# Attention and mixing on one core: bits and picks in the score banks, turned blocks four to a bank

## What was changed

The bank m_ps is gone: bits and picks are uses of the two score banks, in the order tile 0, tile 1, bits, tile 2, tile 3, picks, tile 4, tile 5 of a head; both picks are made at once and read by two activations instead of four. The bank set free is a third one for turned blocks, and the blocks of all key blocks follow one another in these banks, four to a bank, so that an upper or lower half is 512 columns wide. The halves lie in a ring of 24 blocks. Values follow by key block: per step two, and one and three around the end of a group of three tiles. The upper halves of the weights move from VectorE to GpSimd. Semaphores follow (m_ps's two and exp_done become st_ready and st_free).

```diff
+BLOCKS = 4
+RING = 24
...
-        part_lo = at("part_lo", [P, 2, S], F32R)
+        part_lo = nc.alloc_sbuf_tensor_at("part_lo", [P, 2, S], F32R, offset=after_inputs)
...
-        turned_hi = at("turned_hi", [P, 3, S], F32R)
-        turned_lo = at("turned_lo", [P, 3, S], F32R)
+        turned_hi = at("turned_hi", [P, RING * P], F32R)
+        turned_lo = at("turned_lo", [P, RING * P], F32R)
...
-        turn = [psum(f"turn{n}", [P, 512]) for n in range(2)]
+        turn = [psum(f"turn{n}", [P, 512]) for n in range(3)]
         o_ps = psum("o_ps", [P, 512])
-        m_ps = psum("m_ps", [P, 512])
-        banks = [st[0][:, 0, :], st[0][:, 1, :], st[1][:, 0, :], st[1][:, 1, :], turn[0][:, :], turn[1][:, :], o_ps[:, :], m_ps[:, :]]
+        banks = [st[0][:, 0, :], st[0][:, 1, :], st[1][:, 0, :], st[1][:, 1, :], turn[0][:, :], turn[1][:, :], turn[2][:, :], o_ps[:, :]]
...
+        USES = T + 2
+
+        def tile_use(g):
+
+            h, t = divmod(g, T)
+            extra = 0 if h == n_heads - 1 else (t >= 2) + (t >= 4)
+            return 2 + USES * h + t + extra
+
+        def bits_use(h):
+            return 0 if h == 0 else 2 + USES * (h - 1) + 2
+
+        def codes_use(h):
+            return 1 if h == 0 else 2 + USES * (h - 1) + 5
+
+        def banks_of(u):
+            return range(6 * u // BLOCKS, (6 * u + 6) // BLOCKS)
...
+                if w == 0:
+                    pool.wait_ge(wa_loaded, 32)
+                pool.tensor_scalar(wa_hi[:, cols], wa_raw[:, cols], 1.0, 1.0, ALU.mult, ALU.mult).then_inc(wa_hi_done, 1)
...
             def bit_products(h):
 
-                b = h % 2
+                b, n = h % 2, bits_use(h)
                 pe.wait_ge(splits, SPLITS * h)
-                need(pe, misc_free, MISC_USES * h)
+                pe.wait_ge(st_free, n - 1)
                 for c in range(2):
                     cols = slice(c * HALF, (c + 1) * HALF)
-                    for n, (lhs, rhs) in enumerate(((z_w[:, 0, c, :], part_hi), (z_w[:, 0, c, :], part_lo), (z_w[:, 1, c, :], part_hi))):
-                        mm = pe.matmul(m_ps[:, 0:HALF], lhs, rhs[:, b, cols], start=(c == 0 and n == 0), stop=(c == 1 and n == 2))
-                mm.then_inc(misc_ready, 1)
-
-            def code_product(h, c):
-
-                pe.wait_ge(misc_free, MISC_USES * h + 1 + c)
-                pe.matmul(m_ps[:, 0:HALF], pick[:, c, :], bits[h % 2][:, :], start=True, stop=True).then_inc(misc_ready, 1)
+                    for i, (lhs, rhs) in enumerate(((z_w[:, 0, c, :], part_hi), (z_w[:, 0, c, :], part_lo), (z_w[:, 1, c, :], part_hi))):
+                        mm = pe.matmul(st[n % 2][:, 0, 0:HALF], lhs, rhs[:, b, cols], start=(c == 0 and i == 0), stop=(c == 1 and i == 2))
+                mm.then_inc(st_ready, 1)
+
+            def code_products(h):
+
+                n = codes_use(h)
+                pe.wait_ge(st_free, max(n - 1, bits_use(h) + 1))
+                for c in range(2):
+                    mm = pe.matmul(st[n % 2][:, c, 0:HALF], pick[:, c, :], bits[h % 2][:, :], start=True, stop=True)
+                mm.then_inc(st_ready, 1)
 
             def score_tile(g):
 
                 h, t = divmod(g, T)
-                b = h % 2
+                b, n = h % 2, tile_use(g)
                 rows = slice(t * P, (t + 1) * P)
                 if t == 0:
                     pe.wait_ge(placed[b], PLACED * (h // 2 + 1))
-                    pe.wait_ge(misc_free, MISC_USES * (h + 1))
                     if h == 0:
                         pe.wait_ge(first_codes, 2)
-                need(pe, exp_done, g - 1)
+                pe.wait_ge(st_free, max(n - 1, codes_use(h) + 1) if t == 0 else n - 1)
                 for lhs, rhs, first in ((xq[b], xk[b], True), (yq[b], yk[b], False)):
                     for c in range(2):
-                        mm = pe.matmul(st[g % 2][:, c, 0:HALF], lhs[:, rows], rhs[:, c * HALF:(c + 1) * HALF], start=first, stop=not first)
+                        mm = pe.matmul(st[n % 2][:, c, 0:HALF], lhs[:, rows], rhs[:, c * HALF:(c + 1) * HALF], start=first, stop=not first)
                 mm.then_inc(st_ready, 1)
 
-            def turn_pair(u):
-
-                g, i = divmod(u, PAIRS)
-                pe.wait_ge(exp_done, GROUP * (g + 1))
-                for n in range(2):
-                    need(pe, lo_done, 2 * (u - 1) + n + 1)
-                    keys = slice((2 * i + n) * P, (2 * i + n + 1) * P)
-                    for t in range(GROUP):
-                        mm = pe.matmul(turn[n][:, t * P:(t + 1) * P], prob[:, (GROUP * g + t) % T, keys], ident[:, :],
-                                       start=True, stop=True, is_transpose=True)
-                    mm.then_inc(turn_ready, 1)
-
-            def values(u):
-
-                g, i = divmod(u, PAIRS)
+            def turn_blocks(u):
+
+                for block in range(6 * u, 6 * u + 6):
+                    m, place = divmod(block, BLOCKS)
+                    g, r = divmod(block, 6 * GROUP)
+                    j, t = divmod(r, GROUP)
+                    if r == 0:
+                        pe.wait_ge(st_free, tile_use(GROUP * g + GROUP - 1) + 1)
+                    if place == 0:
+                        need(pe, lo_done, m - 2)
+                    mm = pe.matmul(turn[m % 3][:, place * P:(place + 1) * P], prob[:, (GROUP * g + t) % T, j * P:(j + 1) * P], ident[:, :],
+                                   start=True, stop=True, is_transpose=True)
+                    if place == BLOCKS - 1:
+                        mm.then_inc(turn_ready, 1)
+                    elif r == 6 * GROUP - 1:
+                        mm.then_inc(turned_even, 1)
+
+            def values(kb):
+
+                g, j = divmod(kb, 6)
                 h = g // 2
-                if i == 0:
+                if j == 0:
                     need(pe, o_out, g)
                     pe.wait_ge(v_splits, 2 * (h + 1))
-                pe.wait_ge(lo_done, 2 * (u + 1))
-                for n in range(2):
-                    cols = slice(n * HALF, (n + 1) * HALF)
-                    for rhs, first, last in ((turned_hi, i == 0 and n == 0, False), (turned_lo, False, i == PAIRS - 1 and n == 1)):
-                        mm = pe.matmul(o_ps[:, 0:HALF], v_pair[h % 3][:, 2 * i + n, :], rhs[:, u % 3, cols], start=first, stop=last)
+                pe.wait_ge(lo_done, (GROUP * kb + GROUP - 1) // BLOCKS + 1)
+                at = (GROUP * kb) % RING * P
+                for rhs, first, last in ((turned_hi, j == 0, False), (turned_lo, False, j == 5)):
+                    mm = pe.matmul(o_ps[:, 0:HALF], v_pair[h % 3][:, j, :], rhs[:, at:at + HALF], start=first, stop=last)
                 mm.then_inc(pv_done, 1)
+
+            def values_step(w):
+
+                if w > 0 and (w - 1) % PAIRS == 0:
+                    values(2 * w - 2)
+                if w > 0:
+                    values(2 * w - 1)
+                if w % PAIRS != 0:
+                    values(2 * w)
 
             pe.wait_ge(set_up, SET_UP)
             first_bits()
-            first_codes_products()
-            for s in range(TILES + TO_VALUES):
+            pe.wait_ge(const_loaded, CONST_LOADS)
+            pe.wait_ge(set_up, SET_UP + 1)
+            code_products(0)
+            for s in range(TILES + TO_VALUES + 1):
                 h, t = divmod(s, T)
                 if s < TILES:
                     score_tile(s)
                 if 0 <= s - TO_TURN < TILES:
-                    turn_pair(s - TO_TURN)
+                    turn_blocks(s - TO_TURN)
                 if h + 1 < n_heads:
-                    if t == 0:
+                    if t == 1:
                         bit_products(h + 1)
-                    if t == 1:
-                        code_product(h + 1, 0)
                     if t == 3:
-                        code_product(h + 1, 1)
-                if s >= TO_VALUES:
-                    values(s - TO_VALUES)
+                        code_products(h + 1)
+                if 0 <= s - TO_VALUES <= TILES:
+                    values_step(s - TO_VALUES)
...
             def threshold(h):
 
-                act.wait_ge(misc_ready, MISC_USES * h + 1)
-                act.activation(bits[h % 2][0:ZR, :], m_ps[0:ZR, 0:HALF], ACT.Sign,
-                               bias=below_zero[0:ZR, 0:1]).then_inc(misc_free, 1)
-
-            def key_codes(h, c):
-
-                cols = slice(HALF * c, HALF * (c + 1))
-                act.wait_ge(misc_ready, MISC_USES * h + 2 + c)
-                act.activation(xk[h % 2][D:P, cols], m_ps[0:D, 0:HALF], ACT.Sign, scale=-1.0, bias=code_bias[0:D, 0:1])
-
-            def query_codes(h, c):
-
-                cols = slice(HALF * c, HALF * (c + 1))
-                act.activation(xq[h % 2][D:P, cols], m_ps[D:P, 0:HALF], ACT.Relu, scale=BIG,
-                               bias=code_bias[D:P, 1:2]).then_inc(misc_free, 1)
+                n = bits_use(h)
+                act.wait_ge(st_ready, n + 1)
```

(137 more changed lines are left out.)

1 line of the change is left out of this document (removed).

## The computation

```python
q_bits = (np.einsum('bhsd,dk->bhsk', q, proj) > 0)
k_bits = (np.einsum('bhsd,dk->bhsk', k, proj) > 0)
mask = q_bucket[:, :, :, None] == k_bucket[:, :, None, :]
scores = scale * np.matmul(q, k.transpose(0, 1, 3, 2))
scores = np.where(mask, scores, -1000000000.0)
attn = np.exp(scores - np.max(scores, axis=-1, keepdims=True))
attn = attn / (np.sum(attn, axis=-1, keepdims=True) + 1e-09)
x = np.matmul(attn, v)
...
k = np.maximum(xk @ w_k, 0.0); v = k * k @ w_v
x = sigmoid(xr @ w_r) * v
...
out = (u * (w_spatial @ layernorm(v) + b_spatial)) @ w_out
```

## Where the time went without the edit

| | |
|---|---|
| median of 3 runs | 590.3 us (589.57 to 591.98) |
| the profiled execution's own time | 588.98 us |
| its span in the trace | 587.2 us |
| TensorE busy in the span | 554.3 us, 94% |
| VectorE, ScalarE, GpSimd busy | 367.8, 334.0, 244.5 us |
| stretch 180 to 240 us (attention): TensorE, VectorE, ScalarE, GpSimd busy | 58.51, 52.46, 54.29, 33.29 us of 60 |
| granted TensorE clock | 1.00 in every stretch |

### Its profile

One profiled execution on the slowest core, in us unless ns is written; L12 is line 12 of the kernel. 1 busy time (PEld: TensorE's weight loads), 2 busy tenths in 40 slices (PEclk: granted clock), 3 DMA queues, 4 the chain that ended last, 5 costly groups with the idle time before them and its releaser, 6 DMA issues.

```text
span 587.2 us, 9231 instructions
## 1 busy us (share of the span) xinstructions
PE 554.3 (94%) x3200; PEld 518.8 (88%) x3200; DVE 367.8 (63%) x624; ACT 334.0 (57%) x682; POOL 244.5 (42%) x223
## 2 busy tenths in 40 slices
PE   2899999999999999979998999999999999999997
PEld 1699989898999899859998999999988999889996
DVE  3588888888888888988987364354013464034440
ACT  2799989899999899776527454444102411224112
POOL 3735396766676672336990000000499280000000
PEclk9999999999999999999999999999999999999999
DMA  7979966666666754114000000000420000200002
GB/s 193 304 184 291 155 132 151 144 149 149 149 149 148 150 122 109 28 28 146 26 2 0 0 0 0 0 0 1 170 91 2 0 2 19 89 1 0 1 15 94
DMA packets 34216, 49.79 MB, mean 85 GB/s; under 512 B 16000, under 2 KB 18432, under 8 KB 34176
## 3 DMA queue, kind: packets, MB, share of 16 engines
q1 hardware_dynamic: 33504, 48.37, 33.0%
q10 hardware_dynamic: 672, 0.92, 0.6%
HBM read 24.06 MB, written 3.19 MB: 46 GB/s over the span
## 4 chain that ended last, share of the span: by engine, by line
PE 65%; DVE 11%; DMA 8%; ACT 6%; issue 6%; SPq 2%; POOL 0%; ACTq 0%; DVEq 0%; POOLq 0%
PE st L590 22%; PE turn L590 14%; DMA recip_rows<-recips 6%; PE st L536 6%; PE turn L547 6%; PE o_ps L562 6%; PE o_ps L590 5%; PE m_ps L590 5%; DVE turned_lo L870 2%; PE m_ps L515 2%; DVE xm_lo L905 2%; ACT prob L704 2%; DVE row_min L864 2%; ACT turned_hi L711 2%; DVE shifted L900 2%
## 5 line engine op out<-in xcount | busy, mean ns | idle before, releaser
L864 DVE TENSOR_REDUCE row_min<-st 128x1 f32<-128x768 f32 x96 | 91.4, 952 | 26.8 <-PE st L536 26.7
L870 DVE TENSOR_TENSOR turned_lo<-turn,turned_hi 128x384 fp32r<-128x384 f32 x192 | 97.5, 549 | 8.4 <-ACT turned_hi L711 8.1
L711 ACT ACTIVATE turned_hi<-turn 128x384 fp32r<-128x384 f32 x192 | 84.1, 489 | 17.2 <-PE turn L547 15.1
L704 ACT ACTIVATE prob<-st,row_min 128x768 f32<-128x768 f32 x96 | 86.8, 904 | 11.8 <-DVE row_min L864 10.7
L547 PE MATMUL turn<-ident,prob 128*128 128x128 f32 x576 | 81.8, 277 | 2.0 <-DVE turned_lo L870 1.9
L562 PE MATMUL o_ps<-turned_hi,v_pair 128*128 128x384 f32 x192 | 73.6, 383 | 8.0 <-DVE o_sb L879 7.3
L547 PEld LDWEIGHTS turn<-ident,prob 128*128 128x128 f32 x576 | 65.2, 140 | 14.0 <-issue 8.0
L562 PE MATMUL o_ps<-turned_lo,v_pair 128*128 128x384 f32 x192 | 64.5, 336 | 0.0
L443 POOL TENSOR_SCALAR x_hi<-x_t 128x384 fp32r<-128x384 f32 x16 | 9.2, 577 | 121.5 <-PE st L590 109.4
L536 PE MATMUL st<-xk,xq 128*128 128x384 f32 x192 | 50.6, 344 | 3.6 <-DMA yk<-part_lo 2.6
L407 POOL TENSOR_TENSOR x_t<-o_sb,recip_b 64x768 f32<-64x768 f32 x16 | 29.8, 1861 | 51.1 <-DMA recip_b<-recip_rows 50.9
(11 more groups left out here) (216 smaller groups left out, 1386.4 us busy)
## 6 DMA issues: line engine op xcount, KB each, us to landing
raw<-in_q_t SPq DMA_DIRECT2D x16, 192.0 KB, 4.6
raw<-in_k_t SPq DMA_DIRECT2D x16, 192.0 KB, 4.8
xk<-part_hi SPq DMA_DIRECT2D x16, 192.0 KB
xq<-part_hi SPq DMA_DIRECT2D x16, 192.0 KB
yq<-part_lo SPq DMA_DIRECT2D x16, 192.0 KB
v_raw<-in_v SPq DMA_DIRECT2D x16, 192.0 KB, 4.9
o_moved<-o_sb SPq DMA_DIRECT2D x16, 192.0 KB
recip_b<-recip_rows SPq DMA_DIRECT2D x16, 192.0 KB, 4.9
```

Source lines behind the costliest of these rows:

```text
L704: act.activation(prob[:, g % T, :].rearrange("p (c k) -> p c k", c=2), st[g % 2][:, :, 0:HALF], ACT.Exp, scale=-1.0, bias=row_min[:, t:t + ...
L711: act.activation(turned_hi[:, u % 3, n * HALF:(n + 1) * HALF], turn[n][:, 0:HALF], ACT.Copy).then_inc(hi_done, 1)
L864: dve.tensor_reduce(row_min[:, g % T:g % T + 1], st[g % 2][:, :, 0:HALF], AX_XY, ALU.min).then_inc(min_done, 1)
L870: dve.tensor_tensor(turned_lo[:, u % 3, cols], turn[n][:, 0:HALF], turned_hi[:, u % 3, cols].bitcast(F32), ALU.subtract).then_inc(lo_done, 1)
```

## Timing with the edit

Run time went up by 0.73%.

The changed kernel takes 595.2 us (median, 594.13 to 596.89) against 590.8 us (the median of before, now of five runs): a ratio of 1.0073, 95% interval 1.005 to 1.0096. It is slower. Its profiled execution has a span of 592.3 us against 587.2 us.

A forecast was written before the change was run, and what follows sets the result against it. TensorE was taken to set the pace: 14.0 us of work in a 14.68 us head. Waiting of 0.65 us a head was to become 0.35 to 0.4, saving 4 to 5 us: 586.0 us, range 578 to 594.

The forecast's parts named there:

- What bounds the stage: Attention heads around the change: TensorE sets the pace, and the chain of waits hardly leaves it in a 14.68 us head.
- what there was to win: TensorE's waiting per head: about 0.65 us, 10.4 us over 16 heads, all that could be won.
- TensorE's own work: Per head of six steps: scores, turns and values 6 x 2.10 us, plus 1.41 for bits and picks, 14.0 us.
- most old waits would go: TensorE's waits in each head: 0.65 us becomes 0.35 to 0.4, about 4 to 5 us saved in all.
- the new wait behind the picks: Score tile after the picks, needing the bank of the tile just before: about 0.3 us a head of new waiting.
- the forecast's own sum: After picks: about 2.3 us from end of scores to end of exponential, against 2.1 us of TensorE work to fill.
- The strongest way to be wrong: Minimum or exponential later after both bits and picks: 1.0 us a head waiting, near 596 us; slower had chance 0.23.

## Looking back

### Why the prediction was wrong

The forecast was 586 us, faster; the kernel took 595.2 us, slower by 0.73%, outside the range of 578 to 594.

**What bounds the stage was right; what there was to win was put too high.** TensorE's own work was put at 14.0 us of a head of 14.68, which left 0.65 us a head to be won. In no trace does a head after the first take less than 14.5 us. But TensorE's matmuls stood idle only 5.4 us from 60 to 240 us (some twelve heads), 0.45 us a head, and 3.0 us of that were three long waits for an output copy.

**That most old waits would go was wrong; this is the step that failed.** The forecast let 0.65 us of waiting a head shrink to 0.35 to 0.4, with 0.3 for the new wait behind the picks and little else left. In the changed kernel the matmuls waited 9.8 us from 60 to 240 us, 0.8 us a head. The wait of the picks for their bank (1.7 us) did go. The wait for the output copy did not: it was 3.0 us at three places and became 4.1 us, 0.34 us in every head. The waits for exponentials came on top, 5.7 us.

**The wait behind the picks was named, and sized too small.** A score tile after the picks has to take the bank of the tile just before it. The forecast had 2.3 us from the scores of tile 3 to the end of their exponential, against 2.1 us of other work for TensorE. That gives 0.2, and it wrote 0.3. The loop took about 2.7 us (204.1 to 206.8), the matmuls of tile 4 stood idle 0.46 and their weight load waited 0.78. What was left out is the output copy of 0.55 us: with the values regrouped, it is due one step later, which puts it on VectorE right ahead of the minimum of tile 3. The diff showed this in the order of VectorE's loop. With three blocks to a bank the matmuls waited 0.58 us at this place with the copy and 0.22 us with the copy cut to 32 columns, which is what the forecast's own sum gives. With four blocks ScalarE is late as well: the exponential of tile 2 holds it until 204.71, and the two upper halves end at 205.80.

**The end of attention was not in the sum.** It counted regular heads only. After the last score tile the changed kernel lost 3.3 us more, since the output copy, one step later there too, stood behind the first mixing work on VectorE: TensorE waited 5.1 us for it, 2.8 us before, and then ran at a granted clock of 0.50 for some 5 us. The mixing stage took 1.7 us of this back.

**The main cause, by parts.** Output copies that come one step later, with the values regrouped, are the largest step: 2.8 us. Sharing the score banks alone costs 0.33% (592.1 us). With the third turn bank and the weight copies on GpSimd beside it the kernel takes 590.7 us, 0.19% over before; that gain is inside the intervals, and neither of its two parts was tried by itself. Regrouping the values, with three blocks to a bank, brings it to 593.6 us (0.57%). In the traces a regular head grows by 0.15 us through this, some 2.3 us in 15 heads, by the copy in the loop behind the picks: with that copy cut to 32 columns this kernel fell by 4.5 us to 589.1, while the same cut took 1.2 us off where the copy stands ahead of tile 2. The end of attention adds 3.2 us, of which mixing takes back 1.9; that it is the copy there was not tried by a run. Four blocks to a bank bring it to 595.2 us (0.73%), a step of 1.6 us that the intervals do not separate from none. So the change is slower because it makes one loop a head, scores, minimum, exponential, scores of the next tile in the same bank, the longest, and then puts a copy into that loop.

**By regular heads alone sharing weighs more.** A regular head took 14.67 us before, 15.00 with sharing alone, 15.15 with the values regrouped too and 15.22 with four blocks to a bank. Sharing is 0.33 of these 0.55 us. The kernel before lost part of that in another way: three of its heads took 15.8 to 16.1 us, and with sharing alone the long waits for output copies in them were gone. This is one execution of each kernel.

**The sharing is not all of it, and undoing it is no cure.** With bits and picks back in a bank of their own the changed kernel took 596.4 us: with two turn banks left, the weight loads of the turns waited 15.5 us for lower halves. The bits alone in their own bank gave 593.1, against 595.9 with two turn banks and all shared. The forecast had no wait after the bits; the trace has 0.2 us for a weight load there, and a head without it was 0.13 us shorter, 2.0 of these 2.7 us.

**The strongest way to be wrong was near the mark, in part by luck.** A minimum or exponential later than thought, both after bits and after picks, was priced at 1.0 us a head and 596 us. It came so after the picks, with 0.46 us. The rest of the way to 595.2 us is the output copies, which this case did not have, and the end of attention.

**What stays open.** What the copy ahead of the minimum costs with four blocks to a bank: there two wide upper halves end at 205.80 and the minimum at 205.87, so that either alone would hold the exponential. The run that took both away (the copy short) moved the exponential ahead of the upper halves and was slower, 605 us, because lower halves, codes and output copies then came later. Also open are the 0.9 us of the later first tile.

### What to carry to other kernels

Where two kinds of work take turns in one pair of buffers, write out the loop through the engines for the worst place, with every instruction that its engines have in front of it there, in program order; a change that moves a copy by one step can move it into that loop. A step with waits on three engines cannot be mended on one: taking an instruction off the front of ScalarE's queue moved the wait to VectorE and to a later tile. Before freeing a buffer for a second use, look at who has waited for the resource that is freed; here the turns had waited little for their banks before (0.7 us in twelve heads), and a third bank had little to give. And look at the ends of the stage as well as at its steady part: a copy that comes one step later can meet the next stage's work there.

### What the runs showed of the hardware

TensorE's clock fell at the end of attention in the changed kernel. Windows of the changed kernel (columns: stretch, its us, busy us of TensorE, of its weight loads, VectorE, ScalarE and GpSimd, then the granted clock, DMA share, GB/s):

```profile
263.00:265.00 2.00, 0.00 (x0) 0.00 (x0) 1.92 (x4) 1.12 (x3) 0.42 (x1) 0.84 0.00 0
265.00:267.00 2.00, 0.87 (x3) 0.87 (x4) 2.00 (x5) 1.79 (x4) 0.00 (x0) 0.50 0.00 0
267.00:269.00 2.00, 2.00 (x8) 2.00 (x7) 1.32 (x4) 0.69 (x2) 0.00 (x0) 0.50 0.00 0
```

TensorE had waited 5.1 us for an output copy that stood behind mixing work on VectorE, and then ran at the lower of its two levels (0.50, 1.2 GHz): its values matmuls of 384 columns followed one another every 0.32 us (267.26, 267.58, 267.90), against 0.18 us at full clock (212.98, 213.16, 213.34). Before, a wait of 2.8 us at the same place left the granted clock at 1.00. The longest wait alone does not tell the two apart: with sharing, the third bank and values and copies in the order of before, the clock was at 0.50 from 262 to 264 us after waits of 0.93 and 1.65 us.

A VectorE instruction on six columns can take ten times its time. In the kernel with three blocks to a bank, the addition to the row sums (L909) beside GpSimd's subtraction (L400):

```profile
215.31 1.84 POOL L400 TENSOR_TENSOR part_lo<-raw,part_hi 128x768 fp32r<-128x768 f32 x1
...
215.36 1.81 DVE L909 TENSOR_SCALAR sums_eps<-sums 128x6 f32<-128x6 f32 x1
```

It ends when the other does, and takes 0.16 us at its shortest. In the median of its 16 times it took 0.16 us before and 0.55 us in the changed kernel. Before, three long heads have it at 1.15 to 1.60 us, just ahead of the output copy that TensorE then waited for. The Trainium skill, "GPSIMD Engine Reference", Specifications, says that GpSimd's interfaces to SBUF are shared with VectorE, with contention for VectorE instructions in a 2-port performance mode or with two inputs from SBUF. The trace agrees as far as the two end together; that it is these interfaces no run here shows.
